# Grouping seven matrix products ahead of six output tiles in each step of a two-layer expert mixture

## The edit

TensorE now does all seven products of step k+1, then all six tiles of step k, in natural order instead of 3, 4, 5, 0, 1, 2. VectorE's work in a step is put in the same order: weight sums, the combinations of the products, then the six additions. Each column sum of the router from the second on is made one product into the following step and read after the second product's combination; the first is made and read at the fourth product. GpSimd makes the piece z22 between its two halves of the weights' low parts. ScalarE scales the first expert's tiles in step 8 between the four roundings of the hidden layer, not in step 7; the second expert's sum is joined to one tile at the end of each of steps 9 to 14, not to three tiles in each of steps 8 and 9.

```diff
@@ -91,18 +92,16 @@
 P1, P6, P5, P7, P2, P3, P4 = range(1, 8)
 NP = len(PRODUCTS)
 LO_11, LO_22, LO_12, LO_21 = range(1, 5)
-TILES = [3, 4, 5, 0, 1, 2]
 EARLY_LOGITS = 4
 LATE_LOGITS = {(-1, 3): 4, (0, 0): 5}
 LATE_TURNS = {(-1, 5): 4, (0, 2): 5}
 SPOTS = NP + TPS
-COLUMNS = [(1, 6), (2, 6), (2, 12), (3, 6), (4, 6), (4, 12), (5, 6), (6, 6)]
-BEGIN = -1
-COLUMNS_READ = [(1, 10), (2, 10), (3, BEGIN), (3, 10), (4, 10), (5, BEGIN), (5, 10), (6, 10)]
-MAX_TURN, MAX_ROW, MAX_SPREAD, MAX_READ, FIRST_ROWS = (0, 5), (0, 7), (0, 9), (0, 11), (1, 1)
-ROWS_DONE = [FIRST_ROWS] + COLUMNS_READ[:-1]
+COLUMNS = [(1, 3)] + [(r + 1, 0) for r in range(1, SINKHORN)]
+COLUMNS_READ = [(1, 3)] + [(r + 1, 1) for r in range(1, SINKHORN)]
+MAX_TURN, MAX_ROW, MAX_SPREAD, MAX_READ, FIRST_ROWS = (0, 6), (0, 7), (0, 9), (0, 10), (1, 0)
+ROWS_DONE = [FIRST_ROWS] + [(r, 10) for r in range(1, SINKHORN)]
 UNSCALED = 2
 MERGE = UNSCALED * QUARTERS
@@ -656,8 +655,8 @@
                     for t in range(TPS):
                         sp.wait_ge(s_ea, TPS * k + t + 1)
-                        row = SCT * s + PARTS * TILES[t]
-                        sp.dma_start(out[row:row + PARTS, :], ACC[:, TILES[t], :]).then_inc(s_out, 16)
+                        row = SCT * s + PARTS * t
+                        sp.dma_start(out[row:row + PARTS, :], ACC[:, t, :]).then_inc(s_out, 16)
                 if k + 2 < STEPS:
                     sp.wait_ge(s_ep, TPS * k + TPS)
                     load_w2(k + 2)
@@ -721,13 +720,13 @@
                 pool.tensor_tensor(GLO[g % 2][:, w], GRAW[g % 2][:, w], GHI[g % 2][:, w].bitcast(F32),
                                    ALU.subtract).then_inc(s_glo, 1)
-            def w_lo(n):
-
+            def w_lo(n, part):
+
+                a, b = ((A22, S1), (S1, S4 + 1))[part]
                 pool.wait_ge(s_ws, 4 * n + 4)
-                for part, (a, b) in enumerate(((A22, S1), (S1, S4 + 1))):
-                    pool.wait_ge(s_wh, 2 * n + part + 1)
-                    pool.tensor_tensor(WL[n % 2][:, a:b, :], WR[n % 2][:, a:b, :],
-                                       WH[n % 2][:, a - A22:b - A22, :].bitcast(F32), ALU.subtract).then_inc(s_wl, 1)
+                pool.wait_ge(s_wh, 2 * n + part + 1)
+                pool.tensor_tensor(WL[n % 2][:, a:b, :], WR[n % 2][:, a:b, :],
+                                   WH[n % 2][:, a - A22:b - A22, :].bitcast(F32), ALU.subtract).then_inc(s_wl, 1)
             def u_lo(n):
                 pool.wait_ge(s_uh, n + 1)
@@ -771,7 +770,8 @@
                 if piece and behind(i, lag, "g_lo"):
                     g_lo(*piece)
                 if lag == 0 and kind == "W" and b == 2:
-                    w_lo(a)
+                    w_lo(a, 0)
+                    w_lo(a, 1)
                 if lag == 1 and kind == "W" and b == 3:
                     u_lo(a)
                 if lag == 0 and kind == "X":
@@ -789,10 +789,13 @@
             def step(k, s, e, q):
                 if k + 2 < STEPS:
-                    w_lo(k + 2)
+                    w_lo(k + 2, 0)
+                if k + 1 < STEPS:
+                    z22(k + 1)
+                if k + 2 < STEPS:
+                    w_lo(k + 2, 1)
                 if k + 1 < STEPS:
                     u_lo(k + 1)
-                    z22(k + 1)
                 if x_stage(k):
                     x_lo_pieces(*x_stage(k))
@@ -962,10 +965,22 @@
             def hidden_hi(n):
+                scaled = iter(range(TPS if n == MERGE + 1 else 0))
+
+                def scale():
+                    for t in itertools.islice(scaled, 1):
+                        acc_scaled(t)
+
+                scale()
                 hi(n, 0, 0, bank(0, TH), s_m, NP * n + P2)
+                scale()
                 hi(n, 1, 1, Z22[:], s_z22, n + 1)
+                scale()
                 hi(n, 0, 1, Z12[:], s_z12, n + 1)
+                scale()
                 hi(n, 1, 0, Z21[:], s_z21, n + 1)
+                for t in scaled:
+                    acc_scaled(t)
             def step(k, s, e, q):
                 n = k + 1
@@ -979,25 +994,22 @@
                     w_hi(k + 2, 1)
                 if n < STEPS:
                     copy_m5(n)
-                if k == MERGE - 1:
-                    acc_scaled()
+                if n < STEPS:
+                    hidden_hi(n)
                 if n < STEPS:
                     u_hi(n)
-                if n < STEPS:
-                    hidden_hi(n)
                 if k == 0:
                     act.wait_ge(s_nm, 1)
                     act.activation(PM[:], PM[:], ACT.Exp, bias=GMX[:, 2:3]).then_inc(s_p0, 1)
                 if x_stage(k):
                     x_hi_pieces(*x_stage(k))
-            def acc_scaled():
-
-                act.wait_ge(s_pc, SINKHORN)
-                act.wait_ge(s_ea, TPS * QUARTERS)
-                for i in range(TPS):
-                    t = TILES[i]
-                    act.activation(ACC[:, t, :], ACC[:, t, :], ACT.Copy, scale=PM[:, 0, t:t + 1]).then_inc(s_as, 1)
+            def acc_scaled(t):
+
+                if t == 0:
+                    act.wait_ge(s_pc, SINKHORN)
+                    act.wait_ge(s_ea, TPS * QUARTERS)
+                act.activation(ACC[:, t, :], ACC[:, t, :], ACT.Copy, scale=PM[:, 0, t:t + 1]).then_inc(s_as, 1)
             logit_x_hi(4)
             copy_m1(0)
@@ -1255,15 +1267,14 @@
                                          in1=hidden(HH, n, f, th).bitcast(F32), op0=ALU.max, op1=ALU.subtract)\
                     .then_inc(s_hl, 1)
-            def add_out(k, s, e, q, i):
-
-                t = TILES[i]
-                acc, y, p = ACC[:, t, :], bank(4 + i % OBANKS), PM[:, e, TPS * s + t:TPS * s + t + 1]
-                dve.wait_ge(s_ep, TPS * k + i + 1)
+            def add_out(k, s, e, q, t):
+
+                acc, y, p = ACC[:, t, :], bank(4 + t % OBANKS), PM[:, e, TPS * s + t:TPS * s + t + 1]
+                dve.wait_ge(s_ep, TPS * k + t + 1)
                 if k % NUNIT:
-                    dve.wait_ge(s_ea, TPS * (k - 1) + i + 1)
-                if k in (MERGE + 1, MERGE + 2):
-                    need(dve, s_sc, min(OBANKS * (k - MERGE - 1) + i + 1, OBANKS * (k - MERGE)))
+                    dve.wait_ge(s_ea, TPS * (k - 1) + t + 1)
+                if k == MERGE + 2 + t:
+                    dve.wait_ge(s_sc, t + 1)
                 if s == 0 and e < UNSCALED:
                     first = (ACC, ACC1)[e][:, t, :]
@@ -1276,52 +1287,45 @@
                     dve.tensor_scalar(acc, y, p, None, ALU.mult).then_inc(s_ea, 1)
                 else:
                     if k == MERGE:
-                        dve.wait_ge(s_as, i + 1)
+                        dve.wait_ge(s_as, t + 1)
                     dve.scalar_tensor_tensor(out=acc, in0=y, scalar=p, in1=acc, op0=ALU.mult, op1=ALU.add)\
                         .then_inc(s_ea, 1)
-                    if k == MERGE + i // OBANKS:
-                        dve.wait_ge(s_ea, TPS * k + i + 1)
-                        dve.scalar_tensor_tensor(out=acc, in0=ACC1[:, t, :], scalar=PM[:, 1, t:t + 1], in1=acc,
-                                                 op0=ALU.mult, op1=ALU.add).then_inc(s_sc, 1)
+
+            def join(t):
+
+                dve.wait_ge(s_ea, TPS * (MERGE + 1 + t) + t + 1)
+                dve.scalar_tensor_tensor(out=ACC[:, t, :], in0=ACC1[:, t, :], scalar=PM[:, 1, t:t + 1],
+                                         in1=ACC[:, t, :], op0=ALU.mult, op1=ALU.add).then_inc(s_sc, 1)
             def step(k, s, e, q):
                 n = k + 1
-                routing(k, BEGIN)
                 if k + 2 < STEPS:
                     w_sums(k + 2)
                 routing(k, 0)
                 if n < STEPS:
                     u2(n)
                 routing(k, 1)
-                add_out(k, s, e, q, 0)
                 routing(k, 2)
-                routing(k, 3)
-                add_out(k, s, e, q, 1)
-                routing(k, 4)
                 if n < STEPS:
                     u3(n)
-                routing(k, 5)
-                add_out(k, s, e, q, 2)
-                routing(k, 6)
+                routing(k, 3)
                 if n < STEPS:
                     lo(n, LO_11, 0, 0, bank(0, TH))
-                routing(k, 7)
-                add_out(k, s, e, q, 3)
-                routing(k, 8)
+                routing(k, 4)
                 if n < STEPS:
                     z12(n)
                     lo(n, LO_22, 1, 1, Z22[:])
-                routing(k, 9)
-                add_out(k, s, e, q, 4)
-                routing(k, 10)
+                routing(k, 5)
                 if n < STEPS:
+                    z21(n)
                     lo(n, LO_12, 0, 1, Z12[:])
-                    z21(n)
-                routing(k, 11)
-                add_out(k, s, e, q, 5)
-                routing(k, 12)
-                if n < STEPS:
                     lo(n, LO_21, 1, 0, Z21[:])
+                routing(k, 6)
+                for t in range(TPS):
```

(26 more changed lines are left out.)

## The program it belongs to

```python
def _moe2_ref(x, w_gate, w1, w2):          # x 2304x512, w1 8x512x1024, w2 8x1024x512
    N, D = x.shape
    E = w_gate.shape[1]
    logits = x @ w_gate
    logits = logits - logits.max()
    P = np.exp(logits)
    for _ in range(8):
        P /= P.sum(1, keepdims=True) + 1e-09
        P /= P.sum(0, keepdims=True) + 1e-09
        P *= N / E
    out = np.zeros((N, D), dtype=np.float32)
    for e in range(E):
        h = np.maximum(x @ w1[e], 0.0)
        ye = h @ w2[e]
        out += P[:, e:e + 1] * ye
    return out.astype(np.float32)
```

## Where the time went without the edit

| what | value |
|---|---|
| median of 3 runs | 2243.33 us (2243.18 to 2244.76) |
| the profiled execution, its own time | 2242.89 us |
| its span in the profile | 2241.1 us |
| PE (TensorE matmul) busy | 2198.1 us, 98% |
| DVE (VectorE) busy | 1546.1 us, 69% |
| POOL (GpSimd) busy | 1211.9 us, 54% |
| ACT (ScalarE) busy | 972.3 us, 43% |
| PE busy from 1200 to 1700 us of the span | 500.00 of 500.00 us, granted clock 1.00 |

### Its profile

One profiled execution on the slowest core, in us unless ns is written; L12 is line 12 of the kernel. 1 busy time (PEld: TensorE's weight loads), 2 busy tenths in 40 slices (PEclk: granted clock), 3 DMA queues, 4 the chain that ended last, 5 costly groups with the idle time before them and its releaser, 6 DMA issues.

```text
span 2241.1 us, 34710 instructions
## 1 busy us (share of the span) xinstructions
PE 2198.1 (98%) x12570; PEld 2018.5 (90%) x12570; DVE 1546.1 (69%) x3317; ACT 972.3 (43%) x1908; POOL 1211.9 (54%) x985
## 2 busy tenths in 40 slices
PE   6799999999999999999999999999999999999999
PEld 5699999999999888888889898988888888888998
DVE  6678788788766777666667666666667666666665
ACT  7756565556543334333343333333343333333332
POOL 7766666666456445454455544445466454545443
PEclk9799999999999999999999999999999999999999
DMA  5333333333321121212222221222212222121221
GB/s 152 87 110 103 107 113 113 106 110 107 98 76 39 48 73 60 76 57 76 65 68 75 86 76 57 76 70 62 76 57 76 91 70 75 57 76 57 76 71 62
DMA packets 142010, 178.57 MB, mean 80 GB/s; under 512 B 10448, under 2 KB 112848, under 8 KB 138768
## 3 DMA queue, kind: packets, MB, share of 16 engines
q1 hardware_dynamic: 141840, 176.36, 25.9%
HBM read 171.53 MB, written 4.79 MB: 79 GB/s over the span
## 4 chain that ended last, share of the span: by engine, by line
PE 94%; POOL 3%; DVE 1%; issue 1%; ACT 1%; DMA 0%; POOLq 0%; SPq 0%; DVEq 0%; ACTq 0%
PE psum L1347 58%; PE psum L1490 31%; PE psum L1418 3%; PE psum L1396 2%; POOL decay L700 1%; POOL qk_split L461 0%; POOL qk_split L714 0%; POOL decay L708 0%; POOL v_lo L768 0%; POOL g_lo L721 0%; DMA neg_cum_rows<-neg_cum 0%; DMA w_pieces<-w_expert 0%; PE psum L1539 0%; ACT probs L817 0%; ACT qk_split L841 0%
## 5 line engine op out<-in xcount | busy, mean ns | idle before, releaser
L729 POOL TENSOR_TENSOR w_pieces_lo<-w_pieces,w_pieces_hi 128x768 fp32r<-128x768 f32 x192 | 406.8, 2141 | 730.8 <-DVE w_pieces L1159 730.8
L1280 DVE SCALAR_TENSOR_TENSOR acc<-psum,route_p,acc 128x512 f32<-128x512 f32 x516 | 385.9, 749 | 241.5 <-PE psum L1347 240.6
L1347 PE MATMUL psum<-u_hi,hidden_lo 128*128 128x512 f32 x1152 | 457.4, 397 | 0.0
L1347 PE MATMUL psum<-u_lo,hidden_hi 128*128 128x512 f32 x1152 | 454.9, 395 | 0.0
L1490 PE MATMUL psum<-x_pieces_hi,w_pieces_hi 128*128 128x384 f32 x1344 | 449.5, 334 | 0.0
L1490 PE MATMUL psum<-x_pieces_hi,w_pieces_lo 128*128 128x384 f32 x1344 | 449.1, 334 | 0.0
L1347 PE MATMUL psum<-u_hi,hidden_hi 128*128 128x512 f32 x1152 | 448.0, 389 | 0.0
L951 ACT ACTIVATE hidden_hi<-z 128x384 fp32r<-128x384 f32 x288 | 149.0, 524 | 415.7 <-DVE z L1249 207.1
L871 ACT ACTIVATE w_pieces_hi<-w_pieces 128x768 fp32r<-128x768 f32 x192 | 183.4, 955 | 245.8 <-DMA w_pieces<-w_expert 204.2
L1490 PEld LDWEIGHTS psum<-x_pieces_hi,w_pieces_hi 128*128 128x128 f32 x1344 | 252.5, 188 | 23.9
L1490 PE MATMUL psum<-x_sums_lo,w_pieces_hi 128*128 128x384 f32 x768 | 258.2, 336 | 0.0
(11 more groups left out here) (134 smaller groups left out, 4109.2 us busy)
## 6 DMA issues: line engine op xcount, KB each, us to landing
w_pieces<-w_expert SPq DMA_DIRECT2D x192, 256.0 KB, 3.1
u_raw<-w_expert SPq DMA_DIRECT2D x96, 512.0 KB, 4.7
g_raw<-w_gated SPq DMA_DIRECT2D x24, 1024.0 KB, 5.0
qk_raw<-qk SPq DMA_DIRECT2D x64, 288.0 KB, 4.3
g_raw<-w_gated SPq DMA_DIRECT2D x24, 512.0 KB, 3.5
neg_cum_rows<-neg_cum SPq DMA_DIRECT2D x32, 288.0 KB, 4.4
out<-acc SPq DMA_DIRECT2D x18, 256.0 KB, 3.4
v_raw<-v_main SPq DMA_DIRECT2D x32, 128.0 KB, 3.0
```

The lines of the kernel that those rows point to most:

```text
L729: pool.tensor_tensor(WL[n % 2][:, a:b, :], WR[n % 2][:, a:b, :], WH[n % 2][:, a - A22:b - A22, :].bitcast(F32), ALU.subtract).then_inc(s_w ...
L1280: dve.scalar_tensor_tensor(out=acc, in0=y, scalar=p, in1=acc, op0=ALU.mult, op1=ALU.add)\
L1347: last = pe.matmul(out_ap, a, b, start=start and i == 0, stop=stop and i == len(passes) - 1)
```

## Forecast, written ahead of the run

TensorE was taken to bound the expert steps at an unchanged 15.7 us each; -1.7 us of router wait plus 1 us of stalls gave about -0.7 us, so 2242.6 us was predicted, range 2240.5 to 2246.0.

## Timing with the edit

New time over old: 0.9944, so faster.

The changed kernel takes 2231.72 us (median of 5 runs, 2231.06 to 2233.91), the kernel before 2243.41 us (5 runs): the ratio is 0.9944, 95% interval 0.9933 to 0.9955, so it is 11.7 us or 0.56% faster. The predicted range was 2240.5 to 2246.0 us, with a chance of 0.04 for faster.

What follows compares the result with a forecast made beforehand.

Steps and rivals of the forecast that it cites:

- TensorE bounds the expert steps: Expert steps: TensorE is the bound, busy for all of 500.00 us between 1200 and 1700 us.
- The pace is the same however matmuls are grouped: Expert steps: product and tile matmuls keep their pace in any grouping, 7 x 1.045 + 6 x 1.39 = 15.7 us a step.
- the cost of switching: Between products and tiles on TensorE: the new order removes no switching cost, as on this pace there is none.
- The router's wait of 1.7 us: TensorE's wait for the router's row scaling ahead of two column sums: 1.7 us that can go.
- Joins and token sums: Second expert's join in six steps, token-piece sums in eight: may stall TensorE 0.1 to 0.2 us each, about 1 us in all.
- the 0.9 estimated: Slack before the sixth product: it starts 5.2 us into a step, work ahead takes about 4.3, leaving 0.9 us.

## Afterwards

### Why the prediction was wrong

- **TensorE bounds the expert steps and stays without waits there: right.** It was busy for 500.00 us of the stretch from 1200 to 1700 us before and after.
- **The pace is the same however matmuls are grouped, so a step stays 15.7 us: wrong, and this is the step that failed.** It was read from one tile that came right after a product (1.39 us for six matmuls) and from twelve product matmuls in a row. No long run of tile matmuls was looked at. In such a run six take 1.36 us. The slower first nine matmuls after each change from 384 to 512 columns, and the few after the change back, cost 200 ns a step with six tile runs and 67 ns with one. Over 95 steps that is 12.7 us; 11.7 us were measured. The fewer slow starts are thus the main cause of the gain, and the forecast had put the cost of switching at nothing. With two tile runs in a step the kernel took 2239.4 us, with three 2244.8 us, against 2244.45 before; the same losses give -6.3 and 0.0 us. From the 17th step on, 79 steps took 1235.56 us before and with three tile runs, 1230.29 with two and 1225.26 in the changed kernel.
- **It isn't a lighter load.** With nearly all weight transfers, most of GpSimd's work, more than half of VectorE's and nearly half of ScalarE's left out in the old order, the kernel took 2244.7 us against 2244.5 before, and a tile still 1.39 us.
- **It goes with the width.** With tile matmuls of 384 columns, as wide as those of the products, in the old order, runs of six took 1.04 us each and the slow start was gone. This was one run, but the 424 product runs in its trace agree. Why the engine needs some matmuls to settle after the change of width isn't shown.
- **The router's wait of 1.7 us goes away: missed, but of little weight.** TensorE's wait for the router's rows ahead of a column sum fell from 1.7 to 0.7 us, but a wait for the first additions of 0.8 us came in, and the wait for the last logits grew from 0.5 to 1.0 us: 2.2 us before, 2.5 after. From 700 to 1200 us TensorE was busy for 496.35 us before and 496.12 after.
- **Joins and token sums stall TensorE by about 1 us: they didn't.** In an ordinary step that began at 1505.0 us the copy of the third product ended at 1508.9; the sixth product, which needs it, began at 1510.2, so there were 1.3 us of slack against the 0.9 estimated, and no wait for that copy stands among TensorE's.
- **The small moves on GpSimd and ScalarE had no term in the sum, and without them the result turns round.** With the grouping alone the kernel took 2520 us: z22, the piece of the hidden layer that GpSimd makes, stood behind 6.6 us of GpSimd's subtractions, and the additions of the tiles stood behind z22. With z22 early as well it took 2378 us: two VectorE subtractions took 4.54 us beside GpSimd's back-to-back work. The changed kernel moves both, z22 between two subtractions and u_hi, ScalarE's rounding of the second layer's weights, behind the hidden pieces. That late u_hi takes away the rest is read from the traces and wasn't tried by itself, nor was the grouping with just these two moves. Nor were the new tile order, the scaling and the joins tried by themselves. The kernel with two tile runs had none of them and still gained what its runs give; that they have no part in the changed kernel's gain rests on the count of the slow starts, by which grouping gives all of it and 1 us more.

### What to carry to other kernels

In this case an engine that was busy for 100% of a stretch could still run faster: count its instructions in the stretch, and compare the starts of the same instruction early and late in a run before saying that an order costs nothing. Where matmuls of two widths alternate, group them in runs that are much longer than the transient (here nine matmuls); runs of twelve gained nothing over runs of six, as the fewer slow starts of the tiles were paid for by longer ones of the products. When a group is made, follow each small operation that frees a bank, since the additions that used to be spread over the step now wait behind everything that is listed ahead of them.

### What the runs showed of the hardware

- After a change from 384 to 512 moving columns the first nine matmuls came 231 ns apart in the mean and all later ones 227, whatever the other engines did. After a run of twelve or more of 512 columns the first six of 384 took 26 ns more than six settled ones, after a run of six only 4. With both widths at 384 there was no such thing.
- A settled matmul took 226.7 ns for 512 columns and 173.3 ns for 384 at a granted clock of 1.00, which is the level of 2.4 GHz. The Trainium skill, "TensorE: Matmul & The Clock Gate", section "Back-to-back issue gap", gives N / 2.4 + 2.5 ns for an isolated gap, 215.8 ns for 512; the fp32r matmuls here, each with a weight load, were 11 ns slower than that, and the measurement decides.
- VectorE and GpSimd held each other up. In the kernel with the grouping and the early z22, with GpSimd busy without a gap from 1504.74 to 1509.81 us, two VectorE subtractions (hidden_lo) with both inputs in SBUF took 4.54 us; one beside which GpSimd did nothing took 0.55 us, and each held one ended 0.41 or 0.42 us after a GpSimd instruction. GpSimd's subtraction for the second layer's weights took 2.71 us in the mean in that kernel and 2.41 in the kernel before. The same VectorE subtraction with one of its inputs in PSUM took 558 ns in the mean in every kernel in which it covered all 384 columns. The Trainium skill, "SBUF — State Buffer", section "Who interferes with whom", says that a VectorE instruction with two SBUF inputs contends with a GpSimd instruction that reads SBUF, and calls the pair of ports that they share an exclusive lock; the trace agrees.
